# Four small-tile sections a batch in place of seven in the first MoE of an attention and two-MoE kernel

## The edit

`round_of(p)` gives the M round that is made in pair p: up to pair 8 in even pairs as before, from pair 9 on in odd ones, one pair earlier than it was. The second scores of q = 1 now have M ahead of them, the other half moves to q = 3, M is alone at q = 5 and goes with first scores and packed rows at q = 7. First scores of batches from 3 on come in two pieces (448 and 128 columns) in place of three. The second scores use banks 6 and 7 and wait for all four results of the pair, after M. Transposes of packed rows move to q = 0 of the next batch, those of the first softmax to q = 6. The steps of the softmaxes and the four copies of the output banks (`copy_o`) are placed anew.

```diff
+def round_of(p):
+    if PLAIN <= p <= PF:
+        return p // 2 + 1 if p % 2 == 0 else None
+    return (p + 3) // 2 if p > PF and p % 2 == 1 and (p + 3) // 2 < ROUNDS else None
+def turns_at(b):
+    return 6 if b else 5
...
-                if 1 <= b < B - 1:
+                if b == 1 or u == 0 and b < B - 1 and b > 1:
                     scores1(b + 1, 1 + u)
...
             def side(p):
-                if q % 2 == 0 and p // 2 + 1 < ROUNDS:
-                    m_block(p // 2 + 1)
-                if q == 1 and b + 1 < B:
-                    scores2(2 * b + 2)
-                if q == 5 and b + 2 < B:
+                if round_of(p) and p % 2 == 0:
+                    m_block(round_of(p))
+                if q == 0 and 2 <= b < B - 1:
+                    packed_t(2 * b + 2)
+                    packed_t(2 * b + 3)
+                if q == turns_at(b) and b + 2 < B:
                     transpose1(2 * b + 4)
+            def side_tiles(p):
+                b, q = divmod(p, PF)
+                if p == PF:
+                    pe.wait_ge(g_done, 4 * p + 4)
+                    packed_t(2 * b + 2)
+                    packed_t(2 * b + 3)
+                if round_of(p) and p % 2 == 1:
+                    m_block(round_of(p))
+                if q in (1, 3) and 1 <= b < B - 1:
+                    pe.wait_ge(g_done, 4 * p + 4)
+                    scores2(2 * b + 2 + q // 2)
                 if q == 7 and b + 2 < B:
+                    pe.wait_ge(g_done, 4 * p + 4)
                     if b + 3 < B:
                         scores1(b + 3, 0)
                     packed(2 * b + 4)
...
                 side(p)
                 second_d(a + 1, 0)
+                side_tiles(p)
                 second_d(a + 1, 1)
                 side_late(p)
...
ScalarE, in a pair:
                 move_p1(p)
+                if b >= 1 and q == 2:
+                    copy_o(b - 1, 1)
                 high_g1(2 * (p - 1))
                 move_u2(p)
+                if b >= 1 and q == 2:
+                    copy_o(b - 1, 2)
                 tanh_pair(p, 0)
-                high_g1(2 * (p - 1) + 1)
-                copy_p5(p)
+                if b >= 1 and q == 2:
+                    copy_o(b - 1, 3)
+                    copy_p5(p)
+                    high_g1(2 * (p - 1) + 1)
+                else:
+                    high_g1(2 * (p - 1) + 1)
+                    copy_p5(p)
...
-                if b >= 1 and q == 1:
-                    if b + 2 < B:
-                        copy_s1(b + 2, 1)
-                    copy_o(b - 1, 0)
-                    copy_o(b - 1, 1)
-                    if b + 2 < B:
-                        copy_s1(b + 2, 2)
-                    copy_o(b - 1, 2)
-                    copy_o(b - 1, 3)
+                if 1 <= b < B - 2 and q == 1:
+                    copy_s1(b + 2, 1)
...
VectorE, in a pair (low_g1, minus_pair(p, 0), low_g1 and add_pair stand before this as they did):
+                if 1 <= b < B - 1:
+                    if q in (2, 4):
+                        max2_(nxt + q // 2 - 1)
+                        sub2(nxt + q // 2 - 1)
+                    if q == 6:
+                        sum2_(nxt + 1)
+                        norm2(nxt + 1)
+                    if q == 7:
+                        at_low_part(b + 1, 0)
                 for i in range(1, 4):
                     minus_pair(p, i)
...
+                if round_of(p):
+                    m_round_first(round_of(p))
+                if 1 <= b < B - 1 and q in (1, 3):
+                    turn2(nxt + q // 2)
+                if round_of(p):
+                    m_round_last(round_of(p))
```

More of the change, by code:

```diff
@@ L95, in s1_piece @@
         return slice(t * U1, (t + 1) * U1), slice(0, U1)
-    lo, hi = (0, P, P + BANK - U1, S)[t:t + 2]
+    if b == 2:
+        lo, hi = (0, P, P + BANK - U1, S)[t:t + 2]
+    else:
+        lo, hi = (0, BANK - D, S)[t:t + 2]
     at0 = D if t == 0 else U1
@@ L101, in s1_pieces @@
 def s1_pieces(b):
-    return 2 if b < 2 else 3
+    return 3 if b == 2 else 2
 def s1_before(b):
@@ L287, in s1_bank @@
     def s1_bank(b, n, t):
-        return 2 * n + t if b == 0 else 6 * t + n if b == 1 else n + (6 if (b, t) == (2, 2) else SIDE)
+        return 2 * n + t if b == 0 else 6 * t + n if b == 1 else n + (6 if b > 2 or t == 2 else SIDE)
     def s2_bank(w):
-        return 2 if w == 1 else 6 if w == 3 else SIDE
+        return 2 if w == 1 else 6 if w >= 3 else SIDE
     def t1_banks(n):
@@ L297, in pk_bank @@
     def pk_bank(n):
-        return SIDE + n % 2
+        return (SIDE if n < 4 else 6) + n % 2
     def pt_bank(n):
-        return 2 * n if n < 2 else SIDE + n % 2
+        return 2 * n if n < 2 else (6 if n in (4, 5) else SIDE) + n % 2
     sem = nc.alloc_semaphore
@@ L434, in load_k @@
                 for t in range(2):
-                    sp.wait_ge(s1_done, s1_before(b) - (b > 2) * (1 - t))
+                    sp.wait_ge(s1_done, s1_before(b))
                     sp.dma_start(K[:, :, t * U1:(t + 1) * U1], rows[:, :, t * U1:(t + 1) * U1]
@@ L1097, in side_late @@
                 b, q = divmod(p, PF)
-                if q == 1 and b + 1 < B:
-                    pe.wait_ge(turn2_done, 2 * b + 2)
-                    if b + 2 < B:
-                        pe.wait_ge(s1_out, s1_copied(b + 2) + 2)
-                    scores2(2 * b + 3)
-                if q == 5 and b + 2 < B:
+                if q == turns_at(b) and b + 2 < B:
                     pe.wait_ge(tcopy_done, 2 * b + 4)
                     transpose1(2 * b + 5)
[L1106 to L1110, removed]
             def side_free(p, bank):
@@ L1118, in side_free @@
                     pe.wait_ge(s1_out, s1_copied(2) + 2)
[L1119 to L1122, removed]
-                    if b + 2 < B:
-                        pe.wait_ge(s1_out, s1_copied(b + 3))
-                elif q == 5 and b + 2 < B:
+                elif round_of(p):
+                    pe.wait_ge(mb_ready, 4 * (round_of(p) - 2) + 1 + bank - C11)
+                elif q == 0 and 1 <= b < B - 1:
+                    pe.wait_ge(ppc_ready, 2 * b + 4)
+                elif q == turns_at(b) and b + 2 < B:
                     pe.wait_ge(tcopy_done, 2 * b + 5)
-                elif q == 7 and b + 2 < B:
-                    pe.wait_ge(ppc_ready, 2 * b + 6)
             def pair(p):
@@ L1461, in move_p1 @@
                 wait(act, add_done, 2 * k)
+                b, q = divmod(p - 1, PF)
+                if q in (1, 3) and 1 <= b < B - 1:
+                    act.wait_ge(turn2_done, 2 * b + 2 + q // 2)
+                    if q == 1 and b + 2 < B:
+                        act.wait_ge(s1_out, s1_copied(b + 2) + 2)
+                if p - 1 == PF:
+                    act.wait_ge(ppc_ready, 2 * b + 4)
+                if q == 7 and b + 2 < B:
+                    act.wait_ge(pn_done, 2 * b + 6)
+                    if b + 3 < B:
+                        act.wait_ge(s1_out, s1_copied(b + 3) + 1)
                 nc.scalar.copy(banks[:, U2B, 0:U1], banks[:, C11, 0:U1]).then_inc(p1_moved, 1)
@@ L1535, in _ @@
                     exp2(2)
[L1536 to L1542, removed]
+                if 1 <= b < B - 2 and q == 4:
+                    exp1(nxt + 2)
+                if 1 <= b < B - 1 and q == 7:
+                    at_high_part(b + 1, 1)
+                    at_high_part(b + 1, 2)
                 if b == 0 and q == 7:
                     at_high_part(1, 0)
-                if q % 2 == 1 and (p - 1) // 2 + 1 < ROUNDS and p > PLAIN:
-                    m_sums((p - 1) // 2 + 1, 0)
+                if round_of(p - 1):
+                    m_sums(round_of(p - 1), 0)
                 tanh_pair(p, 1)
                 tanh_pair(p, 2)
-                if q % 2 == 1 and (p - 1) // 2 + 1 < ROUNDS and p > PLAIN:
-                    m_sums((p - 1) // 2 + 1, 1)
+                if round_of(p - 1):
+                    m_sums(round_of(p - 1), 1)
                 tanh_pair(p, 3)
-                if q % 2 == 0 and p // 2 + 1 < ROUNDS:
-                    m_round(p // 2 + 1)
+                if b >= 1 and q == 1:
+                    copy_o(b - 1, 0)
+                if round_of(p):
+                    m_round(round_of(p))
                 if q % 2 == 0 and 2 * p - 1 < FC:
@@ L1559, in _ @@
                     exp1(5)
-                if 1 <= b < B - 2 and q == 3:
-                    exp1(nxt + 2)
+                if 1 <= b < B - 1 and q in (2, 4):
+                    exp2(nxt + q // 2 - 1)
+                if 1 <= b < B - 2 and q == 4:
                     exp1(nxt + 3)
-                if b >= 1 and q == 1:
-                    if b + 2 < B:
-                        copy_s1(b + 2, 1)
-                    copy_o(b - 1, 0)
-                    copy_o(b - 1, 1)
-                    if b + 2 < B:
-                        copy_s1(b + 2, 2)
-                    copy_o(b - 1, 2)
-                    copy_o(b - 1, 3)
-                if b + 2 < B and q == 5:
+                if 1 <= b < B - 2 and q == 1:
```

(63 more changed lines are left out.)

## The computation

```python
p_packed = sm_attn(p, k, v)                # 32 rows per head: "first" scores, softmax, product with v
out = sm_attn(q, p_packed, p_packed)       # "second" scores, softmax, product
x = out.transpose(0, 2, 1, 3).reshape(B * S, H * D)
h = x @ w_in;   x = (h - tanh(h)) @ w_out                      # first MoE
h = x @ w_in2;  x = (s * maximum(h, 0)**2 + b) @ w_out2        # second MoE
```

## Baseline

| what | value |
|---|---|
| time, median of 3 runs | 1385.58 us (1384.75 to 1385.73) |
| the profiled execution's own time | 1385.45 us |
| its span | 1383.6 us |
| PE busy | 1372.9 us, 99% of the span |
| DVE busy | 1007.5 us, 73% |
| ACT busy | 727.8 us, 53% |
| PE in the chain that ended last | 95% |

### Its profile

How to read it: one execution, slowest core, us unless ns; L and a number is a source line. 1 busy time by engine, 2 the same in 40 slices (tenths; PEclk the granted TensorE clock), 3 DMA queues, 4 the chain that set the end, 5 groups by cost and what they waited for, 6 DMA issues and landing times.

```text
span 1383.6 us, 23247 instructions
## 1 busy us (share of the span) xinstructions
PE 1372.9 (99%) x8232; PEld 1123.6 (81%) x8232; DVE 1007.5 (73%) x1782; ACT 727.8 (53%) x1463; POOL 162.7 (12%) x212
## 2 busy tenths in 40 slices
PE   8999999999999999999999999999999999999999
PEld 6777877778787878788899888888888888888887
DVE  7888878787887879776567557855598457845665
ACT  4776666666666665665322334743365334733354
POOL 1123332223332233000000000000000000000000
PEclk9999999999999999999999999999999999999999
DMA  9879889898889876859789757675577557665355
GB/s 367 278 273 313 272 255 283 271 279 277 258 269 259 277 227 225 284 160 336 261 299 345 268 190 251 220 235 188 194 272 234 194 203 267 204 224 198 101 188 195
DMA packets 133457, 342.30 MB, mean 247 GB/s; under 512 B 27104, under 2 KB 63072, under 8 KB 123360
## 3 DMA queue, kind: packets, MB, share of 16 engines
q1 hardware_dynamic: 133200, 340.24, 74.8%
q10 hardware_dynamic: 144, 0.59, 0.1%
HBM read 277.87 MB, written 62.91 MB: 246 GB/s over the span
## 4 chain that ended last, share of the span: by engine, by line
PE 95%; DVE 2%; DMA 1%; ACT 0%; issue 0%; SPq 0%; DVEq 0%; ACTq 0%
PE banks L375 12%; PE banks L376 11%; PE banks L377 11%; PE banks L1035 7%; PE banks L1070 7%; PE banks L1068 7%; PE banks L1034 7%; PE banks L1036 7%; PE banks L1069 7%; PE banks L1142 4%; PE banks L1144 4%; PE banks L1143 4%; PE banks L873 2%; PE banks L854 1%; PE banks L830 1%; DMA w_out_ring<-w_out_parts_scratch 1%
## 5 line engine op out<-in xcount | busy, mean ns | idle before, releaser
L375 PE MATMUL banks<-g_high,w_out_ring 128*128 128x512 f32 x640 | 259.1, 405 | 0.7 <-DMA w_out_ring<-w_out_parts_scratch 0.7
L376 PE MATMUL banks<-g_low,w_out_ring 128*128 128x512 f32 x640 | 251.6, 393 | 0.0
L377 PE MATMUL banks<-g_high,w_out_ring 128*128 128x512 f32 x640 | 249.8, 390 | 0.0
L1034 PE MATMUL banks<-x_operands_wide,w_in_first 128*128 128x512 f32 x448 | 174.3, 389 | 0.0
L1035 PE MATMUL banks<-x_operands_wide,w_in_first 128*128 128x512 f32 x448 | 174.3, 389 | 0.0
L1036 PE MATMUL banks<-x_operands_wide,w_in_first 128*128 128x512 f32 x448 | 174.3, 389 | 0.0
L1068 PE MATMUL banks<-g_high,w_out_ring 128*128 128x512 f32 x448 | 174.3, 389 | 0.0
L1069 PE MATMUL banks<-g_low,w_out_ring 128*128 128x512 f32 x448 | 174.3, 389 | 0.0
L1070 PE MATMUL banks<-g_high,w_out_ring 128*128 128x512 f32 x448 | 174.3, 389 | 0.0
L375 PEld LDWEIGHTS banks<-g_high,w_out_ring 128*128 128x128 f32 x640 | 120.0, 188 | 48.6 <-issue 31.9
L377 PEld LDWEIGHTS banks<-g_high,w_out_ring 128*128 128x128 f32 x640 | 120.3, 188 | 27.5
(11 more groups left out here) (260 smaller groups left out, 2703.9 us busy)
## 6 DMA issues: line engine op xcount, KB each, us to landing
w_out_ring<-w_out_parts_scratch SPq DMA_DIRECT2D x128, 512.0 KB, 5.1
w_out_ring<-w_out_operands_scratch SPq DMA_DIRECT2D x128, 512.0 KB, 3.7
w_in_ring<-w_in SPq DMA_DIRECT2D x32, 1024.0 KB, 7.9
w_in_first<-w_in_operands_scratch SPq DMA_DIRECT2D x30, 1024.0 KB, 5.0
w_in_first<-w_in_operands_scratch SPq DMA_DIRECT2D x30, 768.0 KB, 4.2
qT<-q_T SPq DMA_DIRECT2D x16, 576.0 KB, 8.1
x1T_scratch<-out_store SPq DMA_DIRECT2D x9, 1024.0 KB, 7.5
v_rows<-v_rows SPq DMA_DIRECT2D x8, 1024.0 KB, 8.0
```

The lines of the kernel that those rows point to most:

```text
L375: nc.tensor.matmul(out, high, rhigh, start=first, stop=False)
L376: nc.tensor.matmul(out, high, rlow, start=False, stop=False)
L377: return nc.tensor.matmul(out, low, rhigh, start=False, stop=last)
L1034: nc.tensor.matmul(out, high, xh, start=j in (0, 3) and kp == 0, stop=False, skip_group_check=True)
```

## Expected

TensorE, busy 99% of the span, was taken to set the end. Savings of 5.3 and 3.2 us less costs of 3.9 and 0.9 us gave 3.7 us, so 1381.8 us, range 1377.5 to 1385.5.

## Measured

Change in run time: +1.1%.

The changed kernel takes 1401.12 us (median of 6 runs, 1397.62 to 1403.62) where the kernel before takes 1385.65 us beside it (1383.09 to 1386.73). The ratio is 1.011, with a 95% interval of 1.0098 to 1.0121: 15.5 us more. The forecast was 1381.8 us.

The account below looks back on a forecast made before the run.

Parts of the forecast that it names:

- The saving by fewer sections: TensorE's small-tile sections: entering and leaving costs about 0.31 us each; 17 fewer sections save 5.3 us.
- The wait ahead of pair q = 2: TensorE's wait for ScalarE's copy of first scores, about 0.45 us with refill; six go, saving about 2.7 us.
- The stall by three out copies in pair q = 2: Three 0.54 us copies push VectorE's add back about 1.6 us; some 0.55 us stall in seven batches, 3.9 us lost.
- VectorE's work ahead of the next pair's add: Add starts 1.5 us before its matmul, about 1.0 us free; only the out copies at q = 2 were charged.
- VectorE's softmax, between the adds and the subtractions: Slower case: holds up next pair's add 0.6 us in three more pairs of six batches; chance of slower 0.09.
- the extreme: Slower case's upper end, 1395 us, with q = 2 stall at 1.2 us and softmax delays; 1388 us usual.
- The wait for all four results in pairs 7 and 8: New wait hardly costs where M goes ahead; in pairs 7 and 8, without M, 0.9 us for both.

## Review

### Why the forecast was wrong

The forecast was 3.7 us faster; the kernel became 15.5 us slower. The main cause is that the change moved the low parts of M's sums on VectorE (two subtractions of tiles in SBUF, 1.28 us) from odd pairs, where there was time for them, to even pairs, where they stand ahead of the softmax and of the next pair's add. With them there, VectorE has no time left over when a burst of GpSimd's work lengthens its instructions (the sums to 2.56 us, two subtractions of tanh from 0.82 to 1.77 us before the longest wait): its results come late and TensorE waits up to 2.7 us. In three of the eight slow pairs the sums ran outside the burst, at 1.28 us, and the other instructions alone were lengthened. Two runs show the cause. With these sums put back in odd pairs, and everything else of the change kept, the kernel took 1387.0 us instead of 1401.1. With most of the work of GpSimd's bursts cut it took 1386.6 us, while the same cut saved the kernel before only 1.3 us, though VectorE was busy 22.7 us less with it there and 26.7 us less here: the old order had room for the bursts.

- **The saving by fewer sections was right in mechanism and near in size.** A section in small tiles was put at 0.31 us besides its columns. A pair at q = 4 took 9.58 us with M and 8.31 us without, so M's section cost 1.27 us; joined to another section, M takes 0.88 us, so 0.39 us are saved. The wait ahead of pair q = 2 was put at 0.45 us in six batches, from one row that lies behind a burst. With the slow steps behind it, it cost 0.61 us there, about 0.37 us in four other batches and nothing in batch 6: 2.1 us for 2.7. With GpSimd's bursts cut in both kernels, batches 2 to 6 took 384.6 us in the old order and 379.2 us in the new one. That is 5.4 us less, with the stall of the next point in it, where the forecast's terms come to about 4.3 us for these batches.
- **The stall by three out copies in pair q = 2 was there, near the size forecast.** It was put at 0.55 us a batch. The pair took 8.81 us where the pair at q = 4, with the same matmuls, took 8.31: 0.50 us.
- **The step that failed is VectorE's work ahead of the next pair's add, which the sum put at nothing.** The forecast priced VectorE by undisturbed durations. It named VectorE's softmax, between the adds and the subtractions, as the way to a slower kernel, with 0.6 us in three pairs of six batches, and called 1395 us the extreme (18 times 0.6 us and seven larger stalls come to 1397 us). But with those steps left where the change put them the kernel took 1387.0 us; moving the sums alone was worth 14.1 us. What the forecast left out was in the full diff, where the sums hang on `round_of(p - 1)`, so M in odd pairs means its sums in even ones. It was also in the trace of the kernel before: GpSimd works in bursts about every third pair, and under one VectorE's instructions on two tiles in SBUF can take twice as long or more (a subtraction of tanh at 287.6 us took 1.55 us for a usual 0.46). There the same sums took 2.33 us in an odd pair under a burst, and TensorE was held up by 0.30 us at the start of the next pair, by a copy of ScalarE's that had waited for VectorE; this is the very wait that the forecast took for a usual one. In VectorE's timeline of the kernel before:

```profile
347.13 2.33 DVE L1855 TENSOR_TENSOR m_operands<-m_operands_raw,m_operands 128x512 fp32r<-128x512 f32 x2
```

- **The wait for all four results in pairs 7 and 8 was put at 0.9 us for both; pair 7 alone cost 4.7 us** (15.08 us for 10.40). The forecast gave no working for its figure. In pair 7 (the last of batch 0), VectorE has three softmax steps ahead of it and ScalarE a cast that can wait for a load, and the wait was 2.73 us. Putting the three steps behind the subtractions left a wait of 2.94 us, by ScalarE; putting the section at the pair's end divided the wait over pairs 7 and 8 (with the sums back in odd pairs, 24.3 us for both with that edit and 25.8 without; the kernel before took 20.4). How to be rid of it was not found. By this sum it is why the kernel without the main cause comes out even and not faster; no run without this wait shows it.
- **The clock made the long waits dearer.** Three times in the kernel after, steps of TensorE were long for some 3.4 us behind a wait. Of the stretch behind the 1.84 us wait at 215.0 to 216.9 us, by windows (us of the stretch, PE busy, granted clock, DMA share, GB/s):

```profile
217.00:222.00 5.00, 5.00 (x41) 0.66 1.10 253
222.00:227.00 5.00, 5.00 (x31) 1.00 0.78 241
```

A granted clock of 0.66 over 5 us is 0.34 times 5, so 1.7 us lost: TensorE ran for a part of the stretch at the lower of its two levels, 1.2 GHz. So pair b2 q3 lost 3.74 us to a burst, of which about 2.0 was the wait, and b4 q5 lost 4.51 with a wait of 2.70.

The sum of the loss: seven of the slow pairs, b1 q7, b2 q3, b3 q7, b4 q5, b4 q7, b5 q3 and b6 q7, took 16.6 us more in the change than with GpSimd's bursts cut, b1 q5 2.2 us and pair 7 4.7 us more than in the kernel before. This is 23.5 us. Without these losses the pairs would have been 8.2 us shorter than before: 5.4 us by the new order in batches 2 to 6, 1.6 us by two waits for the add that the kernel before had (b2 q6 took 10.58 us and b3 q4 10.22 us there, where 9.58 is usual), and 1.2 us that was not followed up. 23.5 less 8.2 is the 15.3 us by which the pairs took longer, near the 15.6 us between the two spans.

The Trainium skill bears on the doubled instructions: SBUF — State Buffer, in the section on who interferes with whom, says that a VectorE instruction with two inputs in SBUF contends with a GpSimd instruction that reads SBUF, and that one with at most one such input, outside VectorE's two-port modes, doesn't. The trace agrees on both: the sums' low parts, which read two tiles in SBUF, took 2.56 us for 1.28, and the add of a tile in a PSUM bank to one in SBUF kept its 0.44 us at 382.24 us, inside the same burst. A run that puts the burst's data where GpSimd doesn't read SBUF was not made.

### What to carry to other kernels

Before moving an engine's work from one slot to another, look at what other engines do in both slots over several periods: here a burst about every third pair met a two-pair order, so only eight pairs of the whole run showed the price, and a single batch of the trace can look nearly undisturbed (batch 3 is slow in its last pair alone). Work without a deadline, as the low parts of an operand that is needed two pairs later, goes behind the work that the bottleneck engine waits for. A wait that costs nothing in the usual period has to be checked in the first and last periods, where other work stands ahead of it.

### What the runs showed of the hardware

- VectorE's subtraction of two 128x512 tiles in SBUF takes 0.64 us alone (two in 1.28) and 1.28 us under GpSimd's burst (two in 2.56). With the bursts cut, the 56 of them between 90 and 640 us averaged 707 ns instead of 863.
- The slowing isn't confined to two large tiles: a TENSOR_SCALAR on one 128x18 tile took 0.63 us at 390.2 us and 1.03 us at 562.4 us, both beside GpSimd, where 0.18 is usual.
- TensorE's granted clock fell behind waits of 1.84, 2.70 and 2.73 us, and stayed full behind one of 1.82 us at 153.2 to 155.0 us. With three of VectorE's softmax steps in pair 7 moved, it fell behind a wait of 1.87 us at 154.8 us and stayed full behind one of 2.22 us at 393.6 us. Nothing that these rows show tells why some of these waits were followed by a slow stretch and others not.
- Groups of matmuls in the same tile shape follow each other without a gap (M to second scores, 0.88 us for 512 columns, in line with 0.40 for 224); a change between full and small tiles costs about 0.31 us for the way in and out together by the rows around it, and 0.39 us by the time of a pair with M (9.58 us) and without (8.31 us).
